# Gated linear attention in 24 whole-entry steps in place of 48 half-entry steps

### Which function is being tuned?

```python
B, H, S, D = 4, 8, 768, 48
mag = np.sqrt(a_re * a_re + a_im * a_im)
scale = np.minimum(mag, 0.999) / (mag + 1e-06)
a_re_n, a_im_n = (a_re * scale, a_im * scale)
for t in range(S):
    ar, ai = (a_re_n[:, :, t, :, None], a_im_n[:, :, t, :, None])
    new_re = ar * S_re - ai * S_im
    new_im = ar * S_im + ai * S_re
    kv = np.einsum('bhd,bhe->bhde', k[:, :, t], v[:, :, t])
    S_re, S_im = (new_re + kv, new_im)
    y[:, :, t] = np.einsum('bhd,bhde->bhe', q[:, :, t], S_re)
```

### What was edited?

A step is now a whole batch entry of eight heads: 24 steps in place of 48. VectorE and GpSimd take eight heads in one instruction; PSUM's KV becomes one tile of two banks. Queries and keys are still transposed and evicted four heads at a time, two times per step (x = 0, 1). The factors (near, phases, onward, factors, decays, sine and cosine) are prepared for entry m = n + 2 in step n, and `trig`, `grow`, `fade` and `tail` are kept for two entries in place of four. The output rows of step n - 1 are multiplied, transposed for the gate and multiplied with the gate within step n. The stages of magnitude and phase for two entries are spread over one even step (`first`) and one odd step (`second`). Table loads of ScalarE are named in the program, and the store of the rows is issued from SyncE. The new order of each queue:

The core of the diff:

```diff
-        trig = sb("trig", [P, BH, 2, D])
+        trig = sb("trig", [P, 2, H, 2, D])
-        grow, fade, tail = sb("grow", [P, BH, D]), sb("fade", [P, BH, D]), sb("tail", [P, BH, D])
+        grow, fade, tail = (sb(n, [P, 2, H, D]) for n in ("grow", "fade", "tail"))
...
-        QT = sb("QT", [C2, 4, GH * CHUNKS, 3 * HALF])
-        KT = sb("KT", [C2, 2, GW])
-        SM = sb("SM", [P, 4, GH, CHUNK])
+        QT = sb("QT", [C2, 2, H * CHUNKS, 3 * HALF])
+        KT = sb("KT", [C2, 2 * GW])
+        SM = sb("SM", [P, 2, H, CHUNK])
...
-                nc.vector.tensor_tensor(T[:, j % 2], M[:, g % 2, j], carried(g, CHUNKS + 1 + j), ALU.mult).then_inc(s["t_ok"], 1)
+                nc.vector.tensor_tensor(T[:, j % 2], M[:, n % 2, j], carried(n, CHUNKS + 1 + j), ALU.mult).then_inc(s["t_ok"], 1)
...
-            def score(i, g):
-                for nm in ("q_ev", "k_ev", "q2b_ok"):
-                    wait(pe, s[nm], G(1, i, g))
-                wait(pe, s["masked"], G(2, i, g, -2))
-                for h in range(GH):
+            def score(n):
+                wait(pe, s["k_ev"], 2 * n + 2)
+                wait(pe, s["q2b_ok"], n + 1)
+                wait(pe, s["masked"], 2 * n)
+                for h in range(H):
...
-                        wait(act, s["xt_ok"], rows_before(i, g, 1))
-                        wait(act, s["lg_ok"], rows_before(i, g, -1))
-                        nc.scalar.activation(xT[:, ((g - 1) // 2) % 2], PH[:, 0:DM], ACT.Copy).then_inc(s["xt_out"], 1)
+            def x_rows(n):
+                wait(act, s["xt_ok"], n + 1)
+                wait(act, s["lg_ok"], n - 1)
+                nc.scalar.activation(xT[:, n % 2], PH[:, 0:DM], ACT.Copy).then_inc(s["xt_out"], 1)
```

More of the change, by code:

```diff
@@ L167, in flat, with part @@
             return heads(t, b).rearrange("p h d -> p (h d)")
-        def part(t, hf):
+        def part(t, h):
+            hf = h % 2
             return t[:, hf * BH // 2:(hf + 1) * BH // 2]
[L172 to L206, removed]
+        def early(n):
+            h = n // 2 + 2
+            return h if n >= 0 and n % 2 == 0 and h < HALVES else None
@@ L229, in _ @@
             sp.dma_start(wg[:, :, E:2 * E], moe_w_output_gate.rearrange("(c p) e -> p c e", p=P)).then_inc(s["cst_in"], 16)
-            load_qk(sp, 0, 0)
+            load_qk(sp, 0)
             sp.wait_ge(s["zeroed"], 8)
[L232 to L239, removed]
@@ L258, in tile @@
[L258 to L273, removed]
@@ L274, in _ @@
-            sp.dma_start(cmat[:, 1:3], cst[:, C_STRICT * P:(C_ONES + 1) * P].rearrange("p (m c) -> p m c", c=P)).then_inc(s["tables_in"], 16)
-            sp.dma_start(cvec[:], cst[:, C_MATS * P:C_MATS * P + 256]).then_inc(s["tables_in"], 16)
+            load_v(sp, 0)
+            load_qk(sp, 1)
+            load_v(sp, 1)
+            for h in range(2):
+                sp.wait_ge(s["flip_ok"], h + 1)
+                sp.wait_ge(s["ratio_ok"], h + 1)
+                load_a(sp, h + 2)
+                load_qk(sp, h + 2)
+                load_v(sp, h + 2)
@@ new lines, in rows_out @@
+            def rows_out(n):
+                t, b = divmod(n, B)
+                sp.wait_ge(s["y_out"], n + 1)
+                sp.dma_start(y_dram[t * P + b * S:t * P + b * S + P, :], ysb[:, n % 2]).then_inc(y_st[n % 2], 16)
+            def step(n):
+                if 1 <= n <= NT:
+                    rows_out(n - 1)
+                    if n - 1 + B < NT:
+                        wait(sp, s["y_ok"], n)
+                        load_v(sp, n - 1 + B)
+                if n + 1 + B < NT:
+                    wait(sp, s["q_nat"], n + 2)
+                    wait(sp, s["k_nat"], n + 2)
+                    load_qk(sp, n + 1 + B)
+                h = late(n)
+                if h is not None and h + 2 < HALVES:
+                    sp.wait_ge(s["flip_ok"], h + 1)
+                    sp.wait_ge(s["ratio_ok"], h + 1)
+                    load_a(sp, h + 2)
@@ new lines, in _ @@
+            sp.wait_ge(s["q_nat"], 1)
+            sp.wait_ge(s["k_nat"], 1)
+            load_qk(sp, B)
+            for n in range(NT + 1):
+                step(n)
+                if n == NT - 4:
+                    sp.dma_start(cmat[:, 0], cst[:, C_ID * P:(C_ID + 1) * P]).then_inc(s["tables_in"], 16)
+                    sp.dma_start(cmat[:, 1:3], cst[:, C_STRICT * P:(C_ONES + 1) * P].rearrange("p (m c) -> p m c", c=P)).then_inc(s["tables_in"], 16)
+                    sp.dma_start(cvec[:], cst[:, C_MATS * P:C_MATS * P + 256]).then_inc(s["tables_in"], 16)
@@ L276, in _ @@
             sp.wait_ge(s["tables_in"], 48)
+            for yb in range(2):
+                sp.wait_ge(y_st[yb], NT // 2 * 16)
         @block.gpsimd
@@ L324, in _ @@
+            pool.wait_ge(s["zeroed"], 8)
+            for n in range(NT):
+                faded(n)
+                rotated(n)
         @block.scalar
         def _(act):
[L326 to L331, removed]
@@ new lines, in decays, with onward_out @@
+            def decays(n):
+                x = LX[:, 0:DM].rearrange("p (h d) -> p h d", d=D)
+                wait(act, s["near_ok"], n + 1)
+                wait(act, s["qe_ok"], n - 1)
+                nc.scalar.activation(grow[:, n % 2], x, ACT.Exp).then_inc(s["e_ok"], 1)
+                wait(act, s["ke_ok"], n - 1)
+                nc.scalar.activation(fade[:, n % 2], x, ACT.Exp, scale=-1.0).then_inc(s["e_ok"], 1)
+            def onward_out(n):
+                x = LX[:, 0:DM].rearrange("p (h d) -> p h d", d=D)
+                wait(act, s["next_ok"], n + 1)
+                wait(act, s["k3_nat"], n - 1)
+                nc.scalar.activation(tail[:, n % 2], x, ACT.Exp).then_inc(s["tail_ok"], 1)
@@ new lines, in turned_k, with y_rows @@
+            def turned_k(n, x):
+                wait(act, s["k_turned"], 2 * n + x + 1)
+                wait(act, s["scored"], n)
+                nc.scalar.activation(KT[:, x * GW:(x + 1) * GW], TK[0:C2, :], ACT.Copy).then_inc(s["k_ev"], 1)
+            def y_rows(n):
+                wait(act, s["y_ok"], n + 1)
+                wait(act, y_st[n % 2], n // 2 * 16)
+                wait(act, s["xt_ok"], n - 1)
+                nc.scalar.activation(ysb[:, n % 2], Y[:, 0:DM], ACT.Copy).then_inc(s["y_out"], 1)
@@ L485, in _ @@
-            decays(0, 0)
-            nc.scalar.activation(sine[:, 1:2], tiny[0:1, :], ACT.Sin)
-            angle(0, 0)
-            onward_out(0, 0)
-            rounded(0, 0)
-            steps_out(0, 0)
-            cos_sin(0, 0)
-            def tile(i, more, static):
-                for g in range(GROUPS):
-                    step(i, g, static, more)
-            tile(0, True, True)
-            for i in range(1, TILES - 1):
-                tile(i, True, True)
-            tile(TILES - 1, False, True)
@@ L501, in _ @@
-            for g in range(5):
-                step(TILES, g, True, False)
+            absolute(1)
+            magnitude(1)
+            nc.scalar.preload_act_table(ACT.Ln)
+            logs(0)
+            logs(1)
+            nc.scalar.preload_act_table(ACT.Exp)
+            seed_turn(0)
+            seed_turn(1)
+            decays(0)
+            nc.scalar.preload_act_table(ACT.Sin)
+            angle(0)
+            nc.scalar.preload_act_table(ACT.Exp)
+            onward_out(0)
+            nc.scalar.preload_act_table(ACT.Sin)
@@ L503, in _ @@
+            rounded(0)
+            cos_sin(0)
+            angle(1)
+            nc.scalar.preload_act_table(ACT.Exp)
+            steps_out(0)
+            decays(1)
+            rounded(1)
+            onward_out(1)
+            steps_out(1)
+            nc.scalar.preload_act_table(ACT.Sin)
+            cos_sin(1)
+            for n in range(NT + 1):
+                step(n)
             act.wait_ge(s["lg_out"], NT)
-            for yb in range(2):
-                act.wait_ge(y_st[yb], NT // 2 * 16)
@@ new lines, in rotated, with carried_keys @@
+            def rotated(n):
+                wait(dve, s["trig_ok"], 2 * n + 2)
+                wait(dve, s["ke_ok"], n + 1)
+                wait(dve, s["k_turned"], 2 * n - 2)
+                wait(dve, s["k3_nat"], n - 1)
+                x = ke[:, n % 2].unsqueeze(2).broadcast_to([P, H, 2, D])
+                nc.vector.tensor_tensor(kn[:, n % 2], x, trig[:, n % 2], ALU.mult).then_inc(s["k_nat"], 1)
+            def carried_keys(n):
+                wait(dve, s["tail_ok"], n + 1)
+                wait(dve, s["k_nat"], n + 1)
+                wait(dve, s["kv_ok"], 2 * n - 2)
+                x = tail[:, n % 2].unsqueeze(2).broadcast_to([P, H, 2, D])
+                nc.vector.tensor_tensor(k3n[:, n % 2], kn[:, n % 2], x, ALU.mult).then_inc(s["k3_nat"], 1)
@@ L724, in _ @@
[L724 to L742 removed]
+            flips(1)
@@ L744, in _, with phases @@
+            exact_den(0)
+            exact_rden(0)
+            tangent(0)
+            exact_den(1)
+            signed(0)
+            exact_rden(1)
+            tangent(1)
+            faded(0)
+            log_ratio(1)
```

(128 more changed lines are left out.)

593 lines of the change are left out of this document (198 added, 395 removed).

### Where does the old version spend its time?

One profiled execution on the slowest core, in us unless ns is written; L12 is line 12 of the kernel. 1 busy time (PEld: TensorE's weight loads), 2 busy tenths in 40 slices (PEclk: granted clock), 3 DMA queues, 4 the chain that ended last, 5 costly groups with the idle time before them and its releaser, 6 DMA issues. The chain is left out here.

```text
span 1129.5 us, 27384 instructions
## 1 busy us (share of the span) xinstructions
PE 1021.4 (90%) x10480; PEld 876.2 (78%) x10481; DVE 644.2 (57%) x1373; ACT 563.2 (50%) x910; POOL 210.8 (19%) x193
## 2 busy tenths in 40 slices
PE   5878877888788879889999999999899999999997
PEld 3456656665656667769999999999888888888886
DVE  5577887788779878765555656566642222121210
ACT  7568677767776776205544455444532222222221
POOL 2212131213121322123011110000012222222222
PEclk9567787777787779889999999999999999999999
DMA  9314343342434221084331312230000000000000
GB/s 186 73 33 82 75 90 70 67 99 52 89 61 83 54 58 43 24 278 170 135 121 33 133 65 105 82 112 0 1 1 29 1 28 1 28 8 22 19 10 28
DMA packets 172050, 74.86 MB, mean 66 GB/s; under 512 B 152864, under 2 KB 165280, under 8 KB 171936
## 3 DMA queue, kind: packets, MB, share of 16 engines
q1 hardware_dynamic: 165408, 59.15, 20.9%
q0 software_dynamic: 3072, 9.44, 2.5%
q10 hardware_dynamic: 3456, 4.72, 1.1%
HBM read 63.86 MB, written 9.44 MB: 65 GB/s over the span
## 5 line engine op out<-in xcount | busy, mean ns | idle before, releaser
L1201 PE MATMUL B<-xT,W 128*128 x1488 | 173.0, 277 | 2.5 <-issue 2.4
L1201 PEld LDWEIGHTS B<-xT,W 128*128 128x128 f32 x1488 | 170.7, 193 | 3.0 <-issue 3.0
L1123 DVE TENSOR_TENSOR W2l<-W,W2h 128x768 fp32r<-128x768 f32 x124 | 113.3, 955 | 36.8 <-ACT W2h L1023 36.0
L1391 PE MATMUL L<-zT,high 128*128 128x512 f32 x324 | 126.7, 391 | 2.6 <-DVE low L1347 2.6
L1391 PE MATMUL L<-zT_low,high 128*128 128x512 f32 x324 | 126.8, 392 | 0.0
L1391 PE MATMUL L<-zT,low 128*128 128x512 f32 x324 | 126.7, 391 | 0.0
L1023 ACT ACTIVATE W2h<-W 128x768 fp32r x124 | 104.6, 847 | 33.9 <-PE B L1219 31.5
L303 POOL TENSOR_TENSOR qn<-qe,trig 128x384 f32<-128x384 f32 x48 | 62.9, 1310 | 248.7 <-ACT trig L375 244.7
L1299 POOL TENSOR_TENSOR h_low<-h_full,hz 128x512 fp32r<-128x512 f32 x36 | 46.4, 1289 | 314.2 <-ACT hz L1332 314.2
L1364 DVE TENSOR_TENSOR m<-L,m 128x512 f32<-128x512 f32 x36 | 24.9, 691 | 130.2 <-PE L L1391 130.2
L1332 ACT ACTIVATE hz<-h_full 128x512 fp32r<-128x512 f32 x36 | 22.8, 632 | 149.4 <-DVE h_full L1370 149.4
(11 more groups left out here) (179 smaller groups left out, 2058.5 us busy)
## 6 DMA issues: line engine op xcount, KB each, us to landing
W<-in_moe_w SPq DMA_DIRECT2D x16, 1536.0 KB
are<-in_a_re SPq DMA_DIRECT2D x12, 384.0 KB, 3.9
aim<-in_a_im SPq DMA_DIRECT2D x12, 384.0 KB, 5.1
qin<-in_q SPq DMA_DIRECT2D x24, 192.0 KB, 3.0
kin<-in_k SPq DMA_DIRECT2D x24, 192.0 KB, 3.4
vin<-in_v SPq DMA_DIRECT2D x24, 192.0 KB, 3.2
vblk<-in_v SPq DMA_DIRECT2D x96, 48.0 KB, 2.4
attention_rows<-ysb ACTq DMA_DIRECT2D x24, 192.0 KB, 3.2
```

Of the source, the lines that this page charges most:

```text
L1123: nc.vector.tensor_tensor(W2l[:, g], w2raw[:, bass.ds(base + g * GC, GC)], W2h[:, g], ALU.subtract).then_inc(s["w2_low_ok"], 1)
L1201: ins = nc.tensor.matmul(banks[2 * p + half][:, j % 4 * P:(j % 4 + 1) * P], W1[:, w, c * FF + j * P:c * FF + (j + 1) * P], xf[:, bass.ds(x ...
L1391: ins = nc.tensor.matmul(out_, stationary(a_, c), moving(b_, c), start=(c == 0 and k == 0), stop=(c == count - 1 and k == 2))
```

### How long did it take before?

| what | us |
|---|---|
| median of 3 runs (1126.19 to 1132.36) | 1132.2 |
| the profiled execution's span | 1129.5 |
| attention's steady part, 250 to 320 us: TensorE / VectorE / ScalarE / GpSimd busy, of 70 | 56.4 / 57.4 / 53.3 / 17.5 |
| TensorE's mean granted clock there, as a share of full speed | 0.78 |

### What was expected?

The prediction took a round through the in-order queues as the bound: a pair 41 us in place of 35, one more for the low clock, eleven pairs +77, giving 1205 us, range 1155 to 1250.

### Did it help?

The kernel now needs 10.4% more time.

| kernel | median us (lowest to highest, runs) | ratio to the kernel before (95% interval) |
|---|---|---|
| before | 1130.16 (1126.19 to 1132.36, 4) | 1 |
| changed | 1246.86 (1246.37 to 1249.45, 4) | 1.1042 (1.1009 to 1.1075) |

A forecast was written before the change was run, and what follows sets the result against it.

The forecast's parts named there:

- a closed round through the in-order queues: TensorE's step n+1 waits for logits of n-1, these for ScalarE's row copies; a pair 41 us in place of 35.
- The saving on VectorE: Recurrence, key and mask instructions halved, 34 to 17 per entry; about 2.4 us of VectorE's work per entry saved.
- the fixed part of an instruction: On VectorE, some 0.14 us, from 0.44 us for a 192-column product and about 0.95 for 768 columns.
- The strongest way to the other side: Preparing two ahead lets queues drift, VectorE's load sets the pace: -57, about 1075 us; faster by over 1% 0.17.
- the two periods: Time per pair of entries: 35 us before, 41 us after, plus one us for TensorE's low clock.
- the low clock: TensorE, idling more, is granted its low clock more often: one more us per pair.
- An odd step: Two table loads and four wide activations before the second eviction, arctangent before the rows: about 23 us.
- an even one: Even step: ScalarE's evictions and load, score and values, factors, sine, rows, transposes and logits: about 18 us.
- The score and outputs: TensorE's score and values products within a step, at 0.52 us per 32 passes: 3.1 us.
- Start and end: The longer start, with two entries prepared first, and the two short last steps cancel roughly.

### Why the kernel became slower, and where the prediction was short

**The main cause, foreseen.** The forecast was 1205 us (1155 to 1250), and the measured 1246.9 lies at the upper edge of that range. It was to be slower because in the new order one step's work forms a closed round through the in-order queues: TensorE's next step starts behind the logits of the previous entry, these behind the row copies on ScalarE, these behind sine and cosine, and these behind factors, score and second evictions. That is what happened. Two entries take 47.7 us in place of 37.1, eleven such pairs make the measured 117 us (1130.2 to 1246.9), and TensorE, VectorE and ScalarE are busy only 52, 41 and 44 of 70 us. Moving nothing but the two row copies ahead of the sine gave 1166.9 us, 80 us back. The same instructions in a wholly rearranged order of ScalarE's and TensorE's queues took 1118.6 us, 36.9 us per pair: the larger steps and the double buffers need not cost anything, the order does.

**The saving on VectorE, right in size and without effect.** I counted about 2.4 us less VectorE work per entry and let it bring nothing. Its busy time fell from 644.2 to 594.3 us, 2.1 us per entry. The sum as I wrote it does not give the 0.14 us that it takes as the fixed part of an instruction: 0.44 us for 192 columns and 0.95 for 768 give 0.27. The additions of the kernel before, 0.346 us for 192 columns, do give 0.14, and 0.351 and 0.553 us for 192 and 384 columns of the split and the changed kernel give 0.15. With the instructions split again the changed kernel took 1249.2 us, 2 us more, within the intervals, for 24 us more of VectorE's busy time.

**The strongest way to the other side, not borne out.** I named VectorE as the busiest engine of the kernel before (57.4 of 70 us), and the rival of 1075 us let its load set the pace. With VectorE's recurrence split in the kernel before, 40 us more of its busy time cost 9 us. A busy share of 82% was not by itself the limit.

**What was mis-sized: the two periods.** I put a pair at 35 us before and at 41, with the clock 42, after; measured are 37.1 and 47.7.

- Before: I read 17.7 us between two sine table loads and doubled it. Steps alternate; the next such distance is 19.2 us (270.38 to 289.58). Ten pairs give 37.1. This error made the forecast loss larger. It hid part of the next one, which made it smaller: the forecast had 7 us more per pair, where 10.7 were measured, and that the range still held is partly this luck.
- After: the sum was made with full-clock durations, and the low clock was given one microsecond per pair. An odd step was put at 23 us and took 25.7; an even one at 18 and took 22.3. The odd step comes to its score after 11.6 us, of which ScalarE works 11.0 without a gap. (This holds a square root and its table load, 2.2 us left over from the even step, beside the two loads that the forecast counted.) What follows is longer than at the full clock: score 1.51 us, onward sum 1.65, outputs 1.51 and 1.26, gate transposes 0.90, logits 1.46, where full-clock rows have 0.89, 0.91, 0.89, 0.88, 0.55 and 0.84. That is 3.3 us. The score and outputs that the forecast put at 3.1 us take 2.7 at the full clock and 4.3 here. The same reckoning over the even step gives about 5 us, the largest part of it the first key-value products, 2.87 in place of 1.59. As an estimate from these rows the low clock thus costs some 8 us per pair, and without it the steps would take about 22.4 and 17.3 us, close to my 23 and 18. The low clock, put at one microsecond, is therefore the mis-sized term. Unused products in TensorE's waits of 3.4 to 4.2 us showed part of it directly: 1232.5 us, 14 us less, with the granted clock up from 0.72 to 0.83, and single even steps of 19.1 us in place of 22.3. The rest is read from rows at either level; no run isolates it.
- A term I did not have: in the changed kernel the key-value products of one half of the rows follow each other, 1.59 us for 16 passes at the full clock in place of 0.92. Exchanging two loops in the kernel before gave 1.34 us and 12 us more; letting the halves alternate again in the changed kernel, with the recurrence in four heads, gave 1234.7 us, 12 us less.

**Start and end, as forecast.** The first whole step starts at 45.3 us in place of 35.4, the last ones are short; eleven pairs times the difference already make the whole loss, so the two cancel.

Round, clock and products are not three separate bills: with the order rearranged, the alternating products took the kernel from 1118.6 to 1098.6 us, the filled wait from 1118.6 to 1103.7, and both together gave 1104.9. With the outputs moved ahead of the score TensorE stopped six times before or within a score, for 6.4 us in all and for nothing that the profile shows; what made it stop stays open.

### What carries over to other kernels?

Before queues are rearranged for larger steps, write down for each engine what its next step stands behind and follow the order round all engines: if it closes within a step, its length is the period, and making instructions cheaper that do not lie on it does nothing for it. Independent tails, such as copies of finished rows, belong in front of long functions in the queue, not behind them. Take a period from many steps, price TensorE's part of a round at the clock that its waits will leave it, and do not take the busiest engine for the limit until more work on it has cost as much time.

### What did the runs show of the hardware?

- Products on 64 rows that alternate between the two halves of the rows took 0.92 us for 16 passes, and 1.34 us where only the loops were exchanged (1.60 and 2.32 us at the low clock).
- TensorE's unused work can shorten a kernel: three products per step in a wait took 1246.9 us to 1232.5, and in the rearranged order two in every second step took 1118.6 to 1103.7. In the rearranged kernel with alternating halves the same measure raised the granted clock from 0.79 to 0.84 and gave nothing (1098.6 and 1104.9 us).
- VectorE slows beside GpSimd. The phase product takes 1.129 us on average in the kernel before and 1.946 in the changed one. In both it starts while GpSimd multiplies the queries: that multiplication goes on for 0.3 us more in the kernel before (273.47 to 273.78 us) and for 1.1 us more in the changed one (272.32 to 273.45 us), and the product ends 0.82 us after it in both. The first such product of either kernel, at 26 us, meets no GpSimd work and takes 0.96 us in both. Groups by line, before and after:

```profile
L566 DVE SCALAR_TENSOR_TENSOR turn<-flip,ratio 128x768 f32<-128x768 f32 x10 | 11.3, 1129 | 8.5 <-ACT ratio L357 8.5
```

```profile
L515 DVE SCALAR_TENSOR_TENSOR turn<-flip,ratio 128x768 f32<-128x768 f32 x10 | 19.5, 1946 | 17.6 <-ACT ratio L319 17.6
```

  The Trainium skill, SBUF — State Buffer, section SBUF: two separate sides, gives the two engines one shared pair of ports, held for a whole instruction; these rows agree with it.
